# High and low second products of two steps' tiles in turn, in a windowed mix with an ELU MLP

**Profiler page.** One profiled execution on the slowest core, in us unless ns is written; L12 is line 12 of the kernel. 1 busy time (PEld: TensorE's weight loads), 2 busy tenths in 40 slices (PEclk: granted clock), 3 DMA queues, 4 the chain that ended last, 5 costly groups with the idle time before them and its releaser, 6 DMA issues.

```text
span 1150.2 us, 32110 instructions
## 1 busy us (share of the span) xinstructions
PE 1126.9 (98%) x12848; PEld 1031.2 (90%) x12848; DVE 921.6 (80%) x1463; ACT 885.1 (77%) x1517; POOL 807.4 (70%) x368
## 2 busy tenths in 40 slices
PE   4999999999999999999999999999999999999998
PEld 3788999999999999999999999999999999999997
DVE  7887878787877878878888787878778888787776
ACT  5677878777787777777777777777787777777775
POOL 8988766678666688666787666786666887667410
PEclk9999999999999999999999999999999999999999
DMA  7232123332123221133321133221222211331100
GB/s 226 79 94 73 51 67 93 93 93 66 38 83 93 93 88 58 41 93 93 93 72 53 61 93 93 93 66 41 80 93 93 92 62 33 93 93 55 56 15 15
DMA packets 60759, 88.04 MB, mean 77 GB/s; under 512 B 7208, under 2 KB 40484, under 8 KB 60704
## 3 DMA queue, kind: packets, MB, share of 16 engines
q1 hardware_dynamic: 60704, 87.43, 24.9%
HBM read 62.63 MB, written 24.77 MB: 76 GB/s over the span
## 4 chain that ended last, share of the span: by engine, by line
PE 93%; DVE 4%; ACT 1%; POOL 1%; issue 0%; DMA 0%; DVEq 0%
PE acc L930 48%; PE slot L915 45%; DVE g_lo L843 1%; POOL xt_lo L510 1%; DVE slot L837 1%; DVE slot L831 0%; POOL prod L481 0%; ACT em L679 0%; DVE em L826 0%; ACT em L674 0%; ACT g_hi L691 0%; DMA wg<-in_weight_gen_dram 0%; ACT em L684 0%; DVE wout L790 0%; DVE acc L760 0%
## 5 line engine op out<-in xcount | busy, mean ns | idle before, releaser
L930 PE MATMUL acc<-wout,g_hi 64*128 64x384 f32 x4096 | 545.9, 343 | 4.3 <-ACT g_hi L691 4.1
L930 PE MATMUL acc<-wout,g_lo 64*128 64x192 f32 x4096 | 375.6, 260 | 0.8 <-DVE g_lo L843 0.4
L930 PEld LDWEIGHTS acc<-wout,g_lo 64*128 64x128 f32 x4096 | 372.8, 184 | 3.8 <-DVE g_lo L843 2.7
L930 PEld LDWEIGHTS acc<-wout,g_hi 64*128 64x128 f32 x4096 | 333.3, 187 | 23.6 <-issue 2.7
L843 DVE TENSOR_TENSOR g_lo<-slot,g_hi 128x512 fp32r<-128x512 f32 x512 | 343.9, 688 | 4.9
L691 ACT ACTIVATE g_hi<-slot 128x512 fp32r<-128x512 f32 x512 | 305.2, 596 | 52.9 <-DVE slot L837 26.6
L674 ACT ACTIVATE em<-slot 128x512 f32<-128x512 f32 x352 | 209.1, 594 | 150.5 <-PE slot L915 150.4
L837 DVE SCALAR_TENSOR_TENSOR slot<-em,slot 128x512 f32<-128x512 f32 x352 | 245.0, 696 | 89.7 <-ACT em L684 89.6
L510 POOL TENSOR_TENSOR xt_lo<-x_raw,xt 128x512 fp32r<-128x512 f32 x93 | 118.7, 1290 | 280.1 <-ACT xt L667 280.1
L471 POOL TENSOR_TENSOR prod<-xwin,probs 128x5376 f32<-128x5376 f32 (+2 forms) x34 | 297.5, 8754 | 5.6 <-POOL probs L466 5.0
L684 ACT ACTIVATE em<-em 128x512 f32<-128x512 f32 x352 | 222.7, 633 | 11.2
(11 more groups left out here) (56 smaller groups left out, 406.3 us busy)
## 6 DMA issues: line engine op xcount, KB each, us to landing
xwin<-in_x_dram SPq DMA_DIRECT2D x29, 960.0 KB, 5.6
x_raw<-turned_dram SPq DMA_DIRECT2D x186, 128.0 KB, 2.6
out_dram<-outs SPq DMA_DIRECT2D x32, 384.0 KB, 2.6
turned_dram<-turned SPq DMA_DIRECT2D x124, 96.0 KB, 4.2
wg<-in_weight_gen_dram SPq DMA_DIRECT2D x32, 112.0 KB, 2.5
xwin<-in_x_dram SPq DMA_DIRECT2D x2, 768.0 KB, 4.1
win_raw<-in_moe_w_in_dram SPq DMA_DIRECT2D x24, 64.0 KB, 3.3
wout_raw<-in_moe_w_out_dram SPq DMA_DIRECT2D x4, 384.0 KB, 4.7
```

Source lines behind the costliest of these rows:

```text
L930: last = pe.matmul(acc[t][:, cols], g[rows, f % GBUFS, chunk(t)], wout[rows, f, 0:cols.stop - cols.start], start=(f == 0 and g is g_hi and ...
```

**Old kernel.**

- median of three runs: 1152.55 us
- the profiled execution: its time, its span: 1151.96 us, 1150.2 us
- PE busy: 1126.9 us (98%), 12848 matmuls
- PEld busy: 1031.2 us (90%)
- DVE, ACT, POOL busy: 80%, 77%, 70%
- chain that ended last, by engine: PE 93%, DVE 4%
- chain, by line: L930 48%, L915 45%
- granted TensorE clock, mean: 0.997

**Task.**

```python
w = exp(weight_gen - max(weight_gen)); w = w / (sum(w) + 1e-9)      # over the 7 taps
x_unf = x_pad[:, idx, :].reshape(B, S, K, H, group)                 # B, S = 4, 4096; K, H = 7, 8
x = einsum('bshk,bskhg->bshg', w, x_unf).reshape(16384, 192)
h = x @ w_in                                                        # 192 x 2048
g = where(h > 0, h, exp(minimum(h, 0)) - 1)
out = g @ w_out                                                     # 2048 x 192
```

**Patch.** In each step the high products of ODD[0] and EVEN[0] come first, then the low products of both; then the same for ODD[1] and EVEN[1]. The order of halves was O0 high, O0 low, E0 high, E0 low, O1 high, O1 low, E1 high, E1 low; it is O0 high, E0 high, O0 low, E0 low, O1 high, E1 high, O1 low, E1 low. The waits on `s_row` stand ahead of each half's high products with the same counts; the step that ends the kernel keeps its order. The number of matmuls, their sizes and operands are unchanged.

```diff
-            def tiles_of(b, m, tiles, rows_done):
+            def products_of(b, m, tiles, high, rows_done=None):
 
                 one, two = 2 * m, 2 * m + 1
-                hi = (g_hi, slice(0, 2 * d_model))
-                lo = (g_lo, slice(d_model, 2 * d_model))
-                ge(pe, s_row, rows_done)
-                for n, (f, (g, cols)) in enumerate(((one, hi), (two, hi), (one, lo), (two, lo))):
-                    if n == 2 and tiles == EVEN[0]:
-                        pe.wait_ge(s_split, b.count(CHUNKS, two + 1))
+                g, cols = (g_hi, slice(0, 2 * d_model)) if high else (g_lo, slice(d_model, 2 * d_model))
+                if high:
+                    ge(pe, s_row, rows_done)
+                elif tiles == EVEN[0]:
+                    pe.wait_ge(s_split, b.count(CHUNKS, two + 1))
+                for f in (one, two):
                     for t, rows in zip(tiles, HALVES):
                         last = pe.matmul(acc[t][:, cols], g[rows, f % GBUFS, chunk(t)],
                                          wout[rows, f, 0:cols.stop - cols.start],
-                                         start=(f == 0 and g is g_hi and tiles in (EVEN[0], ODD[0])),
-                                         stop=(f == CHUNKS - 1 and g is g_lo and tiles in (EVEN[1], ODD[1])))
-                        if n == 3:
+                                         start=(f == 0 and high and tiles in (EVEN[0], ODD[0])),
+                                         stop=(f == CHUNKS - 1 and not high and tiles in (EVEN[1], ODD[1])))
+                        if f == two and not high:
                             last.then_inc(s_row, 1)
+
+            def tiles_of(b, m, tiles, rows_done):
+
+                products_of(b, m, tiles, True, rows_done)
+                products_of(b, m, tiles, False)
...
-                tiles_of(*earlier, ODD[0], b.count(STEPS, rows - 2))
+                products_of(*earlier, ODD[0], True, b.count(STEPS, rows - 2))
                 if m == 0:
                     pe.wait_ge(s_out, b.count(TILES, 2 - TILES))
                 if m == PAIRS - 1 and not b.has_next:
+                    products_of(*earlier, ODD[0], False)
                     tiles_of(*earlier, ODD[1], b.count(STEPS, rows + 2))
...
                 pe.wait_ge(s_ghi, b.count(CHUNKS, 2 * m + 2))
-                tiles_of(b, m, EVEN[0], b.count(STEPS, rows))
-                tiles_of(*earlier, ODD[1], b.count(STEPS, rows + 2))
-                tiles_of(b, m, EVEN[1], b.count(STEPS, rows + 4))
+                products_of(b, m, EVEN[0], True, b.count(STEPS, rows))
+                products_of(*earlier, ODD[0], False)
+                products_of(b, m, EVEN[0], False)
+                products_of(*earlier, ODD[1], True, b.count(STEPS, rows + 2))
+                products_of(b, m, EVEN[1], True, b.count(STEPS, rows + 4))
+                products_of(*earlier, ODD[1], False)
+                products_of(b, m, EVEN[1], False)
```

**Predicted.** TensorE's stream was taken to bound the kernel: 1152.5 us plus 33 us for O1's uncovered wait minus 15 us for fewer changes of kind, about 1170 us. The forecast was 1169 us, between 1150 and 1184 us.

**After the run.** Slower: a run takes 2.4% more time than it did.

The changed kernel took 1179.58 us (median of 4 runs, 1179.38 to 1179.77) against 1152.35 us for the kernel before on the same chip: ratio 1.0239, 95% interval 1.0226 to 1.0252. That is 27.2 us more, or 0.107 us in each of the 254 reordered steps. The profiled execution has a span of 1177.7 us at a granted clock of 0.996, so the clock is not the reason (0.997 before). The columns streamed, the instructions and the bytes are the same.

A forecast was written before the change was run, and what follows sets the result against it.

The forecast's parts named there:

- That the wait would be uncovered: O1's high products wait for O0's low ones with only E0's four low products between, instead of eight matmuls (0.57 us).
- the other wait would be free: E1's wait for E0 has O1's high group, over 0.34 us, between and should cost nothing.
- The size of the wait: O1's wait for O0: 0.33 us late uncovered, 0.20 us covered; 0.13 us per step, 33 us in all.
- The saving by fewer changes of kind: Low-to-wider changes in a step fall from four to two at 0.03 us each: 0.06 us per step, 15 us saved.
- the rival named beside it: The 0.03 us is a debt paid once per four low products, so nothing is saved: about 1185 us; no separate chance.
- The rival "nothing saved": The 0.03 us is a debt of the low group, so grouping saves nothing: about 1185 us; no separate chance.

The follow-up runs named there:

- E0: Not a run: the half of a step's second products that the code calls EVEN[0]; no time of its own.
- E1: Not a run: the half of a step's second products that the code calls EVEN[1]; no time of its own.

**Why the direction was right and the two terms were off.**

The prediction was a loss of about 17 us (1169 us, between 1150 and 1184 us); the measured loss is 27.2 us (1179.58 against 1152.35 us), inside the range. Its sum had two terms for the 254 reordered steps: 33 us lost because a wait is uncovered, 15 us saved because low products (192 columns) change to wider ones less often. The wait was the right mechanism; the saving does not exist.

**The main cause.** The kernel never lets two matmuls on different row halves add to one tile at once: each half of a tile pair waits until the other half's low products have finished. With nothing between the last of these products and the half that waits, TensorE's stream loses 0.342 us beyond its normal pace: so placed, the kernel took 1239.28 us, 86.9 us more in 254 steps. Before the change eight matmuls (0.57 us) stood in between and hid it. The change left four low products, which cover about 0.23 us, and the rest, 0.107 us in 254 steps, is the 27.2 us.

- **That the wait would be uncovered: right, and shown three ways.** With one pair of low products instead of two ahead of the wait the kernel took 1208.9 us (0.222 us per step). With only the first two of the four halves grouped, whose grouping alone uncovers this wait, it took 1180.45 us. With both halves of a tile on the same rows and the waits left out, the new order took 1152.26 us and the old one 1152.04 us.
- **That the other wait would be free: right.** The second wait of a step has four high products between, about 0.34 us, just the latency. Grouping only the later two halves, which leaves this wait alone, took 1150.51 and 1150.39 us, none the slower.
- **The size of the wait: 33 us forecast, 27.2 us measured.** The latency was read well from the kernel's last step (0.33 us, measured 0.342), but the cover was taken as 0.20 us, the distance from a low group's first matmul to the next high group's. That distance is short because the next group is the one that makes up for it. Low products cover 0.115 to 0.12 us per pair (0.342, 0.222, 0.107 us left with none, one, two pairs), so 0.235 us for four.
- **The saving by fewer changes of kind: 15 us forecast, none measured. This step failed.** It read 0.37 us for a high group behind a low one and 0.34 us behind the 512-column products, took the difference for a price of the change, and made the saving hang on a longer run of low products keeping its pace of 0.20 us per four. It does not: with all sixteen low products of a step in a row they took 0.22 us per four and the high ones 0.35 us, 0.57 us together, the same as 0.20 and 0.37 us before. So nothing is saved, as the rival named beside it had it. With eight changes per step to a wider kind instead of four the kernel took 1151.21 us (ratio 0.9985 to 1.0004), and with a single high and a single low run per step and no waits 1154.79 us. Low products of 96 instead of 192 columns left the sum of a high and a low group at 0.57 us and the kernel at 1150.51 us: the low group's starts drew in by 0.05 us and the high group's stretched by the same.
- **Why there is nothing to save.** A low product streams 192 columns; halving them changed almost nothing, so in low groups it is not streaming that sets the pace. The loads kept their distance of 0.29 us per four low products, and eight in a row took 0.51 us, 0.128 us per pair of row halves. The best account is that the weight loads pace the low products, and a load is needed for every product in any order. No run here changed the loads themselves, so their share is argued, while that the low products' columns hardly matter is shown. The Trainium skill, page "TensorE: Matmul & The Clock Gate", section "LDWEIGHTS (loading the stationary operand)", gives the columns divided by 1.2 as a load's nanoseconds, an estimate of 107 ns for 128 columns. The trace does not agree for one load, which it records at 184 to 188 ns (medians, kernel before); it shows loads on the two row halves overlapping, a pair of them each 0.13 us in a run of eight.
- **What the two errors did together.** The wait was sized 6 us too high and the saving 15 us too high; the forecast fell about 10 us short. The rival "nothing saved" had been priced at 1185 us; with the measured cover it is the 1180 us that came out. That the time lies in the range owes something to luck: the errors have opposite signs, and with the wait as sized and no saving the forecast would have been 1185 us, above the range.

What stays open: grouping only the later two halves of a step is faster by 1.8 us (1150.39 us, ratio 0.9984, 0.9975 to 0.9993). It is the fastest order of the whole computation here. In its timeline the unchanged first products take 2.07 us per step instead of 2.10 us and the reordered ones gain nothing; no experiment says why.

The stall hardly shows where one would look first. In the changed kernel TensorE stays 98% busy, no group of the second products' matmuls has over 4.1 us of idle time, and the gap in front of the late weight loads is 0.04 us in a step: their group has 34.7 us of idle time against 23.6 us before, 11 us of the 27.2 us, with no cause named. With nothing ahead of the wait the waits add up to 66.5 us in 257 places, of 86.9 us lost. In both only the distance between starts of like groups, before and after, gives the price.

**What to carry to other kernels.**

When a stream is reordered, list each semaphore that the engine waits on for its own earlier work, and compare what stands between in time with the completion latency (0.34 us here): the wait is free while the work between is longer, and every step pays the rest when it is not. Take both numbers from the starts of weight loads, and where the trace has a place with nothing in between, such as a prologue or the last step, it shows the whole latency. Do not read a cost of switching from one group's start distance: add up a whole period, since a narrow group that starts early is paid for by its neighbour.

**What the runs showed of the hardware.**

- A wait on TensorE's own completion holds back the next weight load as well as the matmul: loads 0.62 us apart instead of 0.29 us. With nothing between, these loads start 0.09 us after the recorded end of the last low product (604.11 against 603.66 + 0.36 us); the ends of matmuls are modelled.
- The Trainium skill's page "TensorE: Matmul & The Clock Gate", section "Single matmul latency", gives (398 + N) / 2.4 ns for a single warm bf16 matmul of 128 rows, an estimate of 246 ns at 192 columns. The trace's low products, fp32 of 64 rows at a granted clock of 0.997, have a median of 268 ns and a shortest of 247 ns in the kernel before. The 0.342 us that the stream loses is counted beyond its normal pace and is longer than either.
- Low products of 64 rows with 96 or 192 columns cost nearly the same between high products of 384 columns (1150.51 and 1152.10 us).
- The order of kinds is all but free as long as no wait is uncovered: changing kind after two products the kernel took 1151.21 us (with its waits), and without the waits 1152.04 us after four, 1152.26 us after eight and 1154.79 us after sixteen.
